# Routing two batches in fewer turns, sending their token numbers from turn 20 on, and the first expert product with high parts first

### Which function is being tuned?

```python
# attention: B, H, S, D = 4, 8, 576, 64; blocks of 64 keys
scores = scale * np.matmul(q, k.transpose(0, 1, 3, 2))
scores = np.where(block_i >= block_j, scores, -1e9)
attn = softmax(scores)
x = (attn @ v) -> rows of 2304 tokens, 512 wide
# experts: E = 8, F = 1024
noisy_logits = x @ w_gate + np.log1p(np.exp(x @ w_noise)) * noise
top2 = two largest of each row; top2_w = softmax of the two
for e in range(E):
    h = np.maximum(x[mask] @ w1[e], 0.0)
    out[mask] += top2_w[mask, k, None] * (h @ w2[e])
# last stage: d_ff = 2048
h = out @ w_in
g = h * np.clip(h + 3.0, 0.0, 6.0) / 6.0
result = g @ w_out
```

### What does the change do?

Four lists of constants change, and one function is new. The routing steps of batch 0 move from turns 11 to 19 to turns 11 to 16, those of batch 1 from turns 19 to 27 to turns 19 to 22. The sends of batch 0 start at turn 20 in place of 24, those of batch 1 at turn 25 in place of 29. The first block of expert 0's first product is made by `first_up`: eight matmuls that need only the high part of the gathered rows, then four that need the low part, where before all twelve waited for the low part. The banks of expert 0's first products are rotated by one, so that the first block uses the bank that the third used, and the wait for the last head's output stands before the first block in place of the third.

```diff
--- before.py
+++ after.py
@@ -369,12 +369,13 @@
 
 
         SOFTPLUS_AT = [H * b + 12 for b in range(B - 1)]
-        STEP_AT = [[H * b + 11 + n for n in range(9)] for b in range(B - 2)] + [[27] * 3 + [28] * 3 + [29] * 2]
+        STEP_AT = [[11, 12, 12, 13, 13, 14, 15, 16, 16], [19] * 3 + [20] * 3 + [21] * 2 + [22],
+                   [27] * 3 + [28] * 3 + [29] * 2]
         RANK_AT = [x[6] for x in STEP_AT]
         HOT_AT = (30, 31)
 
         IN_FRONT = 2
-        SEND_AT = [STEP_AT[0][8] + 5, STEP_AT[0][8] + 5 + NT]
+        SEND_AT = [20, 20 + NT]
 
         FIRST_AT = (5, 6, 7, 9)
 
@@ -396,7 +397,8 @@
 
         HEAD_BANKS = (5, 6, 4)
         TAIL_TURNS = (3, 4, 0, 1, 2)
-        TAIL_BANKS = [5 + (FC + n) % 3 for n in range(SUB)]
+        HEAD_AT = [5 + (f + 2) % 3 for f in range(FC)]
+        TAIL_BANKS = [5 + (FC + n + 2) % 3 for n in range(SUB)]
         MORE_BANKS = [5 + (FC + SUB + n) % 3 for n in range(FC + SUB - LEAD)]
         HEAD_WEIGHTS = [(), (), (0,), (1, 2), (3,), (4,), (5, 6, 7), ()]
 
@@ -932,7 +934,7 @@
                     t_unit_hi(j, HEAD_BANKS[j], j)
                 softplus(B - 1)
                 for f in range(FC):
-                    h_unit_hi(LEAD + f, 5 + f % 3, f, HEAD)
+                    h_unit_hi(LEAD + f, HEAD_AT[f], f, HEAD)
                     if f == 2:
 
                         act.wait_ge(o_done, BH)
@@ -1409,7 +1411,7 @@
                         starts = tiles()
                     elif f == 6:
                         places(starts)
-                    h_unit_lo(LEAD + f, 5 + f % 3, f, HEAD)
+                    h_unit_lo(LEAD + f, HEAD_AT[f], f, HEAD)
                     for u in HEAD_WEIGHTS[f]:
                         weights_lo(1, u, 0)
                 for n, j in enumerate(TAIL_TURNS):
@@ -1699,6 +1701,19 @@
                                  (w1_at(slot, c, f), [x[:, c, j0 * P:j1 * P] for x in xt]), c == 0, c == DC - 1)
                 last.then_inc(h_ready, 1)
 
+            def first_up():
+
+
+                dst = bank[:, HEAD_AT[0], 0:HEAD]
+                pe.wait_ge(h_hi, LEAD)
+                for c in range(DC):
+                    for n, w in enumerate(w1_at(0, c, 0)):
+                        t_.matmul(dst, w, xt[0][:, c, 0:HEAD], start=c == n == 0, stop=False)
+                pe.wait_ge(h_lo, LEAD)
+                for c in range(DC):
+                    last = t_.matmul(dst, w1_at(0, c, 0)[0], xt[1][:, c, 0:HEAD], start=False, stop=c == DC - 1)
+                last.then_inc(h_ready, 1)
+
             def down(slot, f, low, j0, j1):
 
                 pe.wait_ge(h_lo, low)
@@ -1716,13 +1731,13 @@
                         pe.wait_ge(o_done, BH - 1)
                     t_unit(HEAD_BANKS[j], j)
                 pe.wait_ge(w_split, WPE)
-                pe.wait_ge(h_lo, LEAD)
+                pe.wait_ge(o_done, BH)
+                first_up()
                 for f in range(FC):
-                    if f == 2:
-                        pe.wait_ge(o_done, BH)
-                    elif f >= 3:
+                    if f >= 3:
                         pe.wait_ge(h_lo, LEAD + f - 2)
-                    up(0, f, 5 + f % 3, 0, LEAD)
+                    if f >= 1:
+                        up(0, f, HEAD_AT[f], 0, LEAD)
                     if f == 1:
                         rank_tokens(B - 1)
                     elif f == 3:
```

### Where does the old version spend its time?

One profiled execution on the slowest core, in us unless ns is written; L12 is line 12 of the kernel. 1 busy time (PEld: TensorE's weight loads), 2 busy tenths in 40 slices (PEclk: granted clock), 3 DMA queues, 4 the chain that ended last, 5 costly groups with the idle time before them and its releaser, 6 DMA issues.

```text
span 1161.5 us, 18287 instructions
## 1 busy us (share of the span) xinstructions
PE 1123.1 (97%) x6632; PEld 1031.8 (89%) x6633; DVE 498.5 (43%) x1039; ACT 409.5 (35%) x763; POOL 253.9 (22%) x325
## 2 busy tenths in 40 slices
PE   5999999979899999999999999899999999999998
PEld 5999999979789888989998989799999999999997
DVE  6556566748234343333333333444333333333222
ACT  5555555424133232333333323333222222222222
POOL 8566576621020000000000002601000100100000
PEclk9999999989899999999999999899999999999999
DMA  8898877433454343434343434621011110100000
GB/s 191 214 226 192 186 171 160 92 124 118 112 190 164 118 163 119 163 117 152 127 149 121 155 119 154 197 65 37 33 31 46 37 42 22 36 27 0 28 1 28
DMA packets 88669, 128.61 MB, mean 111 GB/s; under 512 B 33500, under 2 KB 42972, under 8 KB 88608
## 3 DMA queue, kind: packets, MB, share of 16 engines
q1 hardware_dynamic: 75824, 95.54, 29.0%
q0 software_dynamic: 7280, 21.77, 6.4%
q10 hardware_dynamic: 5504, 10.49, 2.7%
HBM read 87.52 MB, written 31.06 MB: 102 GB/s over the span
## 4 chain that ended last, share of the span: by engine, by line
PE 86%; POOL 4%; issue 3%; DVE 2%; ACTq 2%; ACT 1%; DMA 1%; SPq 0%; POOLq 0%; DVEq 0%
PE bank L1528 24%; PE bank L1530 24%; PE bank L1529 24%; PE bank L1646 6%; PE bank L1562 2%; PE bank L1692 2%; PE bank L1628 2%; PE bank L1627 2%; POOL token_at L734 2%; PE bank L1575 1%; POOL k_hl L701 1%; POOL q_lh L694 1%; PE bank L1607 1%; PE bank L1811 1%; ACTq L429 1%
## 5 line engine op out<-in xcount | busy, mean ns | idle before, releaser
L1499 DVE SCALAR_TENSOR_TENSOR gg<-tt,bank 128x384 f32<-128x384 f32 x96 | 53.2, 554 | 202.2 <-ACT tt L1039 202.2
L1646 PE MATMUL bank<-v_aug,ex 128*128 128x128 f32 x960 | 129.3, 277 | 0.0
L1039 ACT ACTIVATE tt<-bank 128x384 f32<-128x384 f32 x96 | 47.2, 492 | 232.5 <-PE bank L1530 232.5
L1646 PEld LDWEIGHTS bank<-v_aug,ex 128*128 128x128 f32 x960 | 121.8, 192 | 2.4
L1106 DVE TENSOR_REDUCE negmax<-bank 128x1 fp32r<-128x576 f32 (+4 forms) x160 | 83.5, 540 | 83.3 <-PE bank L1562 79.3
L750 POOL DMA_INDIRECT xg<-x_rows,idx x37 | 36.2, 979 | 322.5 <-DVE xtl L1369 313.9
L867 ACT ACTIVATE ex<-bank 128x448 f32<-128x448 f32 (+2 forms) x128 | 61.0, 503 | 83.6 <-PE bank L1628 83.6
L1375 DVE SCALAR_TENSOR_TENSOR ht0l<-bank,ht0h 128x384 fp32r<-128x384 f32 (+1 forms) x64 | 31.4, 491 | 130.0 <-ACT ht0h L912 129.9
L912 ACT ACTIVATE ht0h<-bank 128x384 fp32r<-128x384 f32 (+1 forms) x64 | 28.0, 438 | 158.7 <-PE bank L1530 136.0
L1528 PE MATMUL bank<-xth,wa 128*128 128x384 f32 (+1 forms) x256 | 81.0, 316 | 2.6 <-DVE xtl L1369 1.5
L1530 PE MATMUL bank<-xth,wa 128*128 128x384 f32 (+1 forms) x256 | 80.6, 315 | 0.0
(11 more groups left out here) (227 smaller groups left out, 2925.5 us busy)
## 6 DMA issues: line engine op xcount, KB each, us to landing
stage<-in_moe_w SPq DMA_DIRECT2D x64, 512.0 KB, 3.8
y_slots<-ga SPq DMA_DIRECT2D x42, 256.0 KB, 3.7
k_raw<-in_k_t SPq DMA_DIRECT2D x30, 288.0 KB, 5.1
y_slots<-ybuf ACTq DMA_DIRECT2D x16, 512.0 KB, 3.6
v_tr<-in_v_t SPq DMA_DIRECT2D x16, 288.0 KB, 5.1
out<-obuf SPq DMA_DIRECT2D x6, 768.0 KB, 3.5
q_raw<-in_q_t SPq DMA_DIRECT2D x15, 288.0 KB, 4.1
k_aux<-k_hl SPq DMA_DIRECT2D x30, 144.0 KB, 2.8
```

The costliest lines, as they stand in the source:

```text
L1039: a.activation(tt[:], bank[:, 3 + f % 4, 0:T2], ACT.Relu, bias=0.5, scale=1.0 / 6.0).then_inc(relu_ready, 1)
L1499: d.scalar_tensor_tensor(out=gg[f % 2][:], in0=tt[:], scalar=1.0, in1=bank[:, 3 + f % 4, 0:T2], op0=ALU.min, op1=ALU.mult).then_inc(g_read ...
L1646: last = t_.matmul(bank[:, O_BANK + i, t * ON:t * ON + WN], ex[h % 2][:, at:at + P], v_all[pair % 2][:, v_at:v_at + WN], start=c == 0, sto ...
```

### How long did it take before?

| what | value |
|---|---|
| time, median of 3 runs | 1162.27 us (1161.24 to 1163.65) |
| the profiled execution's own time | 1163.27 us |
| its span | 1161.5 us |
| TensorE busy | 1123.1 us, 97% |
| VectorE, ScalarE, GpSimd busy | 43%, 35%, 22% |
| mean granted TensorE clock | 0.989 of full speed |
| clock from 235.0 to 251.6 us, and from 251.6 to 293.0 us | 0.92, 0.91 |
| TensorE busy from 170 to 235 us | 65.00 of 65.00 us |
| busy share of the DMA engines from 120 to 170 us, and from 170 to 235 us | 0.76, 0.57 |
| one turn of attention, late in the stage | about 7.1 us |

### What was expected?

TensorE was taken to set the time around the change. The seam's -7.5 us, 3 us of stall and 1 us for VectorE's fuller turns gave a net -3.5 us, so 1158.8 us, range 1153 to 1166.

### Did it help?

Slower: a run takes 0.74% more time than it did.

The kernel after takes 1170.92 us (1169.5 to 1172.24, 4 runs), beside 1162.92 us for the kernel before (4 runs): a ratio of 1.0074, with a 95% interval of 1.0057 to 1.009. It is slower by about 8 us. Predicted were 1158.8 us, with a range of 1153 to 1166.

A forecast was written before the change was run, and what follows sets the result against it.

The forecast's parts named there:

- The gain between attention and the first expert: Between attention's end and expert 0's first product: shorter wait for gathered rows and faster matmuls, together -7.5 us.
- the wait for gathered rows: TensorE before the first product: row numbers about 5.5 us sooner, last subtraction hidden for 0.6 us; together about 6.
- the clock: First product's matmuls, at half the full clock: a shorter wait returns up to 2.5 us, 1.5 counted.
- VectorE's fuller turns: VectorE's turns, made fuller by the change, were counted as a loss of 1 us.
- The stall by GpSimd: At head 30, low parts come 1 us late for TensorE; with sends landing later, 3 us of stall counted.
- the 9.25 us that was carried over: GpSimd's time per send turn before the change, against TensorE's 7.1; ten such turns were assumed.
- a way to the other side: Send turns 1.2 us longer, 12 us over ten; TensorE stalls about 13 us in attention, about 1169 us; slower 0.22.

### Why was the prediction wrong?

The kernel after took 1170.92 us, where 1162.92 us were measured before and 1158.8 us were predicted. The main cause of the 8 us is GpSimd. It makes the low parts (the small remainders) of q and k for every head and, in the turns in which it sends token numbers, waits for each pair of sends to land. With the sends in turns 20 to 29 it needs 10.14 us a turn beside TensorE's 7.1 us, falls behind, and its late low parts hold up SyncE; SyncE then issues the loads of v, q and k too late for attention, which ends 18.5 us later. With the sends alone put back to turns 24 and 29 the kernel took 1163.25 us, 1.0006 times the kernel before (0.9996 to 1.0016).

- The gain between attention and the first expert was counted as 7.5 us: 6 from the wait for gathered rows and 1.5 from the clock. That step held and was somewhat too small. From the end of attention to expert 0's second product the stretch fell from 16.42 to 7.16 us, by 9.3 us: 7.0 us of wait (9.55 to 2.57 us) and 2.3 us by which the first products are shorter (6.87 to 4.59 us from the first product's start). There the granted clock had been 0.50 from 254.17 to 259.11 us, and it was 1.00 after the change.
- VectorE's fuller turns were counted as 1 us. With the sends at their old turns attention ended 1.45 us later, in the one trace taken. That held as well.
- The stall by GpSimd was counted as 3 us, as TensorE was to wait for the low parts of head 30. This is the step that failed. Attention ended 18.5 us later; without the 1.45 us of the fuller turns, that is 17 us, and none of it is a wait of TensorE for low parts: those of head 30 were made by 241.57 us, and TensorE read them at 248.79 us. Two things were wrong in the step. The first is the path. GpSimd's delay was set against TensorE's own use of the low parts alone, which comes late: before the change GpSimd started on head 24 at 163.95 us, and TensorE's scores of that head start at 187.36 us. The kernel code has a second reader of the same semaphore with far less to spare: SyncE loads the next q and k only when the low parts of the buffer's old heads are made, and the loads of v stand behind that in its queue. From 130 to 262 us SyncE's waits for low parts came to 1.6 us before and to 22.7 us after, 10.9 us the longest (the two rows below). The second is the length of the send turns, 10.14 us in place of the 9.25 us that was carried over: the wait for the landing summed to 31.8 us over ten turns, 3.2 us each, where it had been 16.1 us over seven, 2.3 us each.
- What the 17 us consist of: 11.3 us in which TensorE stood still for v, and about 4.7 us in which it ran slowly after each stop. The granted clock was 0.88 for the 15.9 us after the first wait and 0.81 for the 14.6 us after the second, which is 0.12 x 15.9 + 0.19 x 14.6 = 4.7 us of full speed. The remaining 1 us holds a wait of 0.8 us for VectorE.
- The prediction named a way to the other side, with a chance of 0.22: send turns 1.2 us longer, a stall of 13 us, 1169 us. It had the right engine and came close to 1170.92 us, but partly by luck: the turns grew by 0.9 us, the stall was 17 us and came by another path, and the larger gain behind attention made up for part of it.

SyncE's waits for low parts from 130 to 262 us (us in total, times, longest), before and after:

```profile
SPq L463 <- POOL k_hl L701: 1.6, 3, 0.6
SPq L465 <- POOL k_hl L703: 22.7, 4, 10.9
```

That GpSimd's lateness is the root, and not SyncE's order alone, is shown by two runs. With the load of v put ahead of the load that waits for GpSimd, the kernel still took 1165.59 us: the wait moved to the load of k, through ScalarE, which copies q and k in order. With the three weight splits, about 4 us each, taken out of GpSimd's send turns (they and two others done in earlier turns), it took 1160.94 us, and the wait for v fell from 11.3 to 3.0 us. With both it took 1158.33 us, 0.9963 times the kernel before (0.9949 to 0.9977), so the gain behind attention is real once attention is hardly held up.

No run took away the wait for the landing, which the kernel code asks of GpSimd before its next turn, so what that wait alone costs stays open.

### What carries over to other kernels?

Before work is moved earlier on an engine that looks idle, list every wait on what that engine makes, the loads that reuse its input buffers too, and take the slack of the tightest one, not that of the final reader. A queue that issues loads in order passes such a delay on to loads that have nothing to do with it: here SyncE stood up to 10.9 us before a load of q, and TensorE then waited 6.2 us for the load of v behind it. The busy share of the whole span does not show this: GpSimd was busy 22% of the span, but 56% of it from 130 to 263 us, where 31.8 us more went to waiting for its sends. Work that the engine could do in an earlier stretch is the first thing to move out of the way: shifting about 12 us of weight splits brought back 10.0 us.

### What was not expected of the hardware?

The landing of the same pair of small sends takes very different times. In the kernel after, GpSimd waited behind its ten pairs between 1.2 and 6.2 us:

```profile
148.75 1.55 POOL L696 TENSOR_TENSOR q_lh<-q_raw,q_aux 64x288 fp32r<-64x288 f32 x2 [5.41 <-DMA token_at<-token_id,address]
...
171.23 1.55 POOL L696 TENSOR_TENSOR q_lh<-q_raw,q_aux 64x288 fp32r<-64x288 f32 x2 [1.26 <-DMA token_at<-token_id,address]
...
203.81 1.53 POOL L696 TENSOR_TENSOR q_lh<-q_raw,q_aux 64x288 fp32r<-64x288 f32 x2 [4.19 <-DMA token_at<-token_id,address]
```

Four of the ten waits took 1.2 to 1.3 us, four took over 4 us. The 6.15 us wait, from 176.95 to 183.10 us, lies over the loads of q, k and v that SyncE issued from 174.44 to 178.73 us. The others follow the same pattern: in the five waits over 3 us the busy share of the DMA engines was 1.05 to 1.18, as the profile counts it, and in the five under 2 us it was 0.02 to 0.49. So the sends landed late where the loads of q, k and v were under way. That is a coincidence in time, seen in all ten; no run took the loads out of the way of the sends to test it.
